# Attention: the products of weights with V one key tile at a time behind the scores

## The edit

The values of a head go out one key tile at a time: key tile 0 behind the scores of key tile 4, 1 behind those of 5, 2 and 3 behind the next head's scores 0, 4 behind 1, 5 behind 2, there ahead of `sums`. `s_pv` counts six per head in place of two, and what waits for it is renumbered.

```diff
@@ -388,7 +388,7 @@
                     fill_2(sp, h, n)
 
             def load_v(h):
-                wait(sp, s_pv, 2 * h - 2)
+                wait(sp, s_pv, KT * (h - 1))
                 sp.dma_start(V[h % 2], vP[h:h + 1].rearrange("o p (k d) -> p (o k) d", k=KT)).then_inc(ld_v[h % 2], 16)
 
             def load_w(m):
@@ -493,16 +493,15 @@
                     mm(PS[:, STB + g, 0:HALF], B2[t][:, at_k], A2[t][:, at_g],
                        start=False, stop=True).then_inc(s_st, 1)
 
-            def values(h, kts):
-
-                pe.wait_ge(s_exp, 2 * (KT * h + kts[-1]) + 2)
-                if kts[0] == 0:
+            def values(h, kt):
+
+                pe.wait_ge(s_exp, 2 * (KT * h + kt) + 2)
+                if kt == 0:
                     pe.wait_ge(ld_v[h % 2], 16 * (h // 2) + 16)
                     wait(pe, s_fin, h)
-                for kt in kts:
-                    for g in range(2):
-                        m = mm(PS[g * D:(g + 1) * D, PVB, 0:HALF + 1], V[h % 2][:, kt, :], PT[:, kt, g, :],
-                               start=(kt == 0), stop=(kt == KT - 1))
+                for g in range(2):
+                    m = mm(PS[g * D:(g + 1) * D, PVB, 0:HALF + 1], V[h % 2][:, kt, :], PT[:, kt, g, :],
+                           start=(kt == 0), stop=(kt == KT - 1))
                 m.then_inc(s_pv, 1)
 
             def sums(h):
@@ -546,19 +545,26 @@
                     products(h, kt)
                     if h == HEADS - 1 and kt in (1, 3):
                         hidden(0, 0, kt // 2, True)
+                    if kt == 0 and h > 0:
+                        values(h - 1, 2)
+                        values(h - 1, 3)
+                    if kt == 1 and h > 0:
+                        values(h - 1, 4)
                     if kt == 2:
                         if h > 0:
+                            values(h - 1, 5)
                             sums(h - 1)
-                            values(h - 1, (3, 4, 5))
                         if h + 1 < HEADS:
                             turn_maxima(h + 1)
-                values(h, (0, 1, 2))
+                    if kt > 3:
+                        values(h, kt - 4)
                 if h % 2 == 0 and h // 2 + 2 < PAIRS:
                     pe.wait_ge(s_mc, h + 2)
                     hashes(h // 2 + 2, RB)
             hidden(1, 1, 0, True)
             sums(HEADS - 1)
-            values(HEADS - 1, (3, 4, 5))
+            for kt in range(2, KT):
+                values(HEADS - 1, kt)
 
 
             def turn_ln(n, b, first):
@@ -756,7 +762,7 @@
             def attended(h):
 
                 p, c = h // 2, h % 2
-                dve.wait_ge(s_pv, 2 * h + 2)
+                dve.wait_ge(s_pv, KT * h + KT)
                 dve.tensor_copy(mu[:, c:c + 1], PS[:, PVB, HALF:HALF + 1]).then_inc(s_rec, 1)
                 dve.wait_ge(s_rec, 6 * h + 5)
                 for g in range(2):
@@ -1032,7 +1038,7 @@
             def weights_of(h, kt, g):
                 act.wait_ge(s_st, 2 * (KT * h + kt) + g + 1)
                 if h > 0 and g == 0:
-                    act.wait_ge(s_pv, 2 * h - 1 if kt < 3 else 2 * h)
+                    act.wait_ge(s_pv, KT * (h - 1) + kt + 1)
                     act.wait_ge(s_acc, (KT - 1) * (h - 1) + max(kt, 1))
                 fn(PT[:, kt, g, 0:HALF], PS[:, STB + g, 0:HALF], ACT.Exp, scale=SCALE).then_inc(s_exp, 1)
 
```

## What the kernel has to compute

```python
mask = q_bucket[:, :, :, None] == k_bucket[:, :, None, :]
scores = scale * np.matmul(q, k.transpose(0, 1, 3, 2))
scores = np.where(mask, scores, -1000000000.0)
scores = scores - np.max(scores, axis=-1, keepdims=True)
attn = np.exp(scores)
attn = attn / (np.sum(attn, axis=-1, keepdims=True) + 1e-09)
return np.matmul(attn, v).astype(np.float32)
# then _moe_ref (x @ w_in, softmax, layer norm, @ w_out) and _moe2_ref (top-1 of 8 experts)
```

## Where the time went without the edit

| | before |
|---|---|
| time, median of 3 | 663.95 us |
| span of the profiled execution | 661.9 us |
| TensorE busy | 582.4 us, 88% |
| VectorE / ScalarE / GpSimd busy | 402.9 / 259.1 / 269.0 us |
| chain that ended last, TensorE's share | 73% |
| `values` (line 504): 384 matmuls | 69.0 us busy, from 38.2 to 249.5 us |
| `products` (lines 492 and 493) | 75.4 and 67.0 us busy |

### One profiled run, no edit

One profiled execution on the slowest core, in us unless ns is written; L12 is line 12 of the kernel. 1 busy time (PEld: TensorE's weight loads), 2 busy tenths in 40 slices (PEclk: granted clock), 3 DMA queues, 4 the chain that ended last, 5 costly groups with the idle time before them and its releaser, 6 DMA issues.

```text
span 661.9 us, 9750 instructions
## 1 busy us (share of the span) xinstructions
PE 582.4 (88%) x2886; PEld 435.8 (66%) x2887; DVE 402.9 (61%) x557; ACT 259.1 (39%) x403; POOL 269.0 (41%) x188
## 2 busy tenths in 40 slices
PE   3789999999999999999999986019999999999994
PEld 1556565565556567888888874007887888888773
DVE  3748888898889557566656663633265465455511
ACT  1254546454545532222222243124245455464410
POOL 4378888788797963222422234630001000100101
PEclk9999999999999999999999997559999999999997
DMA  6789596696672003000000003377156655755400
GB/s 186 168 225 229 136 256 166 180 238 159 168 172 82 12 1 128 0 1 0 0 0 0 0 1 127 133 243 261 40 166 222 225 163 199 255 169 185 141 4 31
DMA packets 39266, 83.90 MB, mean 127 GB/s; under 512 B 7485, under 2 KB 10429, under 8 KB 39232
## 3 DMA queue, kind: packets, MB, share of 16 engines
q1 hardware_dynamic: 31376, 71.04, 36.1%
q10 hardware_dynamic: 5616, 6.12, 3.6%
q0 software_dynamic: 2240, 6.31, 2.5%
HBM read 52.09 MB, written 12.35 MB: 97 GB/s over the span
## 4 chain that ended last, share of the span: by engine, by line
PE 73%; ACT 5%; DVE 5%; issue 5%; DMA 4%; ACTq 3%; POOL 2%; SPq 2%; DVEq 0%; POOLq 0%
PE PS L504 9%; PE PS L492 5%; PE PS L663 4%; PE PS L665 4%; PE PS L664 4%; PE PS L472 4%; PE PS L493 4%; PE PS L644 4%; PE PS L645 4%; PE PS L646 4%; PE PS L577 3%; PE PS L579 3%; PE PS L578 3%; PE PS L535 3%; PE PS L537 3%
## 5 line engine op out<-in xcount | busy, mean ns | idle before, releaser
L1037 ACT ACTIVATE at_PT<-PS 128x384 f32<-128x384 f32 x192 | 85.0, 491 | 105.1 <-PE PS L493 104.5
L1250 POOL TENSOR_TENSOR at_acc<-at_acc,at_PT 128x768 f32<-128x768 f32 x64 | 107.9, 1687 | 10.5 <-ACT at_PT L1037 5.1
L962 DVE TENSOR_TENSOR at_W<-at_raw,at_W 128x2048 f32 (+1 forms) x30 | 67.8, 2289 | 68.1 <-ACT at_W L1105 65.3
L729 DVE TENSOR_REDUCE sb_nm<-PS 128x1 f32<-128x768 f32 x96 | 90.2, 955 | 23.3 <-PE PS L472 19.0
L1325 POOL DMA_INDIRECT out<-at_yb,sb_to x16 | 15.8, 985 | 204.5 <-DVE at_yb L974 204.5
L1105 ACT ACTIVATE at_W<-at_raw 128x2048 f32 (+1 forms) x32 | 60.1, 1909 | 57.6 <-issue 31.0
L492 PE MATMUL PS<-at_A,at_B 102*128 102x384 f32 x192 | 75.4, 393 | 7.8 <-ACT at_PT L1037 7.8
L504 PE MATMUL PS<-at_PT,at_V 128*64 128x385 f32 x384 | 69.0, 493 | 2.2 <-ACT at_PT L1037 2.2
L493 PE MATMUL PS<-at_A,at_B 128*128 128x384 f32 x192 | 67.0, 349 | 0.0
L1280 POOL TENSOR_TENSOR at_cn<-at_eb,sb_mv 128x1024 f32<-128x1024 f32 x12 | 22.7, 1894 | 108.8 <-DVE sb_mv L787 108.8
L472 PE MATMUL PS<-at_B,at_A 76*128 76x384 f32 x192 | 57.5, 388 | 6.8 <-DMA at_B<-at_HB 4.8
(11 more groups left out here) (154 smaller groups left out, 1096.2 us busy)
## 6 DMA issues: line engine op xcount, KB each, us to landing
at_raw<-w SPq DMA_DIRECT2D x32, 1024.0 KB, 5.6
at_A<-at_H SPq DMA_DIRECT2D x32, 192.0 KB, 2.6
at_B<-at_H SPq DMA_DIRECT2D x28, 192.0 KB, 3.7
rows_by_expert<-at_empty SPq DMA_DIRECT2D x19, 257.0 KB, 5.4
at_XS<-rows_by_expert ACTq DMA_DIRECT2D x17, 256.0 KB, 2.6
at_stg<-w_solu SPq DMA_DIRECT2D x16, 256.0 KB, 4.2
at_V<-vP SPq DMA_DIRECT2D x16, 192.0 KB, 3.9
at_Re<-qT SPq DMA_DIRECT2D x4, 384.0 KB, 5.0
```

The lines of the kernel that those rows point to most:

```text
L729: dve.tensor_reduce(nm[:, col:col + 1], slot(h, j), AX.XY, ALU.max, negate=True).then_inc(s_nm, 1)
L1037: fn(PT[:, kt, g, 0:HALF], PS[:, STB + g, 0:HALF], ACT.Exp, scale=SCALE).then_inc(s_exp, 1)
L1250: pool.tensor_tensor(total, PT[:, 0, :, 0:HALF] if kt == 1 else total, PT[:, kt, :, 0:HALF], ALU.add).then_inc(s_acc, 1)
```

## Measured

Run time went up by 9.1%.

The changed kernel takes 732.62 us (median of four executions, 722.92 to 745.32) against 663.84 us; the ratio is 1.0913 (1.0882 to 1.0943), or 60.6 us. The four took 722.92, 726.52, 738.73 and 745.32 us at a mean granted TensorE clock of 0.934, 0.929, 0.901 and 0.903; the ratio is taken from the two shorter ones, since the two longer ones ran in a slower state with a lower clock, and the profile is of the one of 726.52 us.

The account below looks back on a forecast made before the run. TensorE was taken to set the pace in attention, tied to VectorE through `s_fin`. Standing of 46 us, less 7 us of old waits and 5 us of shorter gaps, gave +34 us: 698 us, between 685 and 711 us.

Parts of the forecast that it names:

- The wait per head: TensorE stands about 3.3 us before the first value product in heads 1 to 14, waiting for `s_fin`: 46 us.
- What is given back: In attention, scores' waits for the exponentials (5.2 us) and the values' waits (2.0 us) nearly vanish: 7 us less.
- Shorter gaps of that kind inside the key tiles: Shorter TensorE waits inside attention's key tiles also shrink, giving 4 to 5 us more.
- the sum itself, 46 less 7 less 5: Over attention, TensorE's standing less the waits and shorter gaps given back: +34 us.
- The way to end on the other side: Other waits hold early and hash heads; freed exponentials offset the loop; time near 662 us; chances: faster 0.04, same 0.02.

## Review

### Why the direction was right and the size too small

The main cause is that the new order leaves TensorE too little to do between a head's sums of weights and the first product of weights with V of the next head. That product overwrites the bank that `attended` reads, and must wait until VectorE has inverted the sums and `attended` has read the bank (the signal `s_fin`), 6.35 us after the sums began. TensorE has 3.4 us of work left for that time and stands for the rest in 14 heads, 0.75 us ahead of the transposed maxima, a small product that reuses the bank of the sums, and 2.2 us (1.7 in the last of them) ahead of the product of weights with V; and in most of these heads its granted clock then falls. With VectorE's chain shortened by shorter reciprocals and nothing else changed, the new order takes 677.47 us in place of 724.7 (the mean of 722.92 and 726.52), while the order before takes 658.61 us with them. Moving only the older three key tiles ahead of the sums costs 19 us (683.53 us), moving only the first three forward 21 us (685.3 us).

The forecast was 698 us, 34 us over before: 46 us of standing, less 7 us of old waits, less 5 us of shorter gaps inside the key tiles, with nothing for the clock. Attention became 60.6 us longer, made up as follows.

- **The wait per head** was forecast as 3.3 us in one place, 46 us in all. It came in two, 10.5 us for the bank of the sums and 30.9 us for `s_fin`, 41.4 us in all. The first was not seen: before, the block of older values stood between the sums and the transposed maxima and hid it. It adds nothing to the loop, since it lies inside the same 6.35 us. So the mechanism was right, and the size 4.6 us too large.
- **What is given back**, 7 us of waits, was right in the main: over all of attention the scores' waits for the exponentials fell from 7.8 to 0.9 us. The other 2 us, waits of the values, were read as waits for exponentials, as their row has it; they vanish when VectorE's chain is shortened in the old order, so they were the wait for `s_fin` already (2.2 us over all heads) and became part of the new one. The net of all the waits is 42.3 (10.5, 30.9 and 0.9) less 10.0 (7.8 and 2.2), 32.3 us.
- **"Shorter gaps of that kind inside the key tiles may give 4 to 5 us more"** had the wrong sign. What is left of the loss beyond waits and clock is 60.6 - 32.3 - 21.5 = 6.8 us; with the short reciprocals, where the clock does not fall, the difference of 18.9 us less 11.3 us of waits leaves 7.6 us. A head read from sums to sums agrees: 15.89 us less its two waits (0.75 and 2.22) is 12.92 us, and before it was 12.46 us less 0.18, 12.28 us, so the same work takes 0.6 us more. One signal per key tile at the old places costs nothing (663.79 us), so it is the new places between scores that are paid. Which product loses how much there is not taken apart.
- **The step that failed** is the sum itself, 46 less 7 less 5: it priced TensorE's standing by its length alone and put the clock at nothing, without a reason. The clock fell. Cut into stretches of 2 us from 30 to 300 us, the sum of (1 - granted clock) x 2 us is 23.9 us in the changed trace, 1.7 us before. With the 2.2 us wait filled by products that compute nothing of use it is 0.0, and the kernel takes 703.07 us: 21.5 us, more than a third of the loss, were the clock's. Those 703 us lie in the forecast range of 685 to 711 us. The wrong sign inside the key tiles moved the sum by another 12 us (6.8 us lost in place of 5 won), of which some 7 us were made up by standing and old waits that came out better than forecast.
- **The way to end on the other side**, early heads held by loads and hash bits, did not come: a wait of 2.2 us is there from the second head on (at 53.96 us of the span).

How the clock's part looks on the timeline of TensorE in the changed kernel:

```profile
209.75 0.34 PE L493 MATMUL PS<-at_A,at_B 128*128 128x384 f32 x1
212.31 1.55 PE L503 MATMUL PS<-at_PT,at_V 128*64 128x385 f32 x4 [2.22 <-DVE at_xT L771]
...
214.92 0.52 PE L493 MATMUL PS<-at_A,at_B 128*128 128x384 f32 x1
...
215.92 0.87 PE L503 MATMUL PS<-at_PT,at_V 128*64 128x385 f32 x4
```

Behind the wait the value product of one key tile takes 1.55 us, and the next one, at 215.92, 0.87 us again. From 212 to 216 us the granted clock is 0.57 on average; the two levels are 2.4 and 1.2 GHz, and the products of 0.34 us take 0.52 us. Of the 14 waits of 1.7 to 2.2 us, 10 are followed by such a fall. The Trainium skill, "TensorE: Matmul & The Clock Gate", section "HAM oscillation — how this bites in real kernels", describes a loop that waits 3 to 5 us for data in each turn and so starts the next turn at half the clock. This trace agrees in kind, with falls behind most of the waits and none when they are filled; it differs in that the waits are shorter, 2.2 us, and that not each turn is hit: behind the wait that ended at 162.31 the granted clock stayed at 1.0 up to the next one.

### What to carry to other kernels

Before a product is moved ahead, find the buffer that it overwrites and the engine that frees it, and add up what is left to TensorE between the start of that chain and the product: work that looked like a delay (a block of older products behind the sums) was what covered the chain. Count all waits in that stretch together, as they share it. And where TensorE comes to stand in each turn of a loop, price the clock too: here the waits cost 32.3 us net and the lower clock behind them 21.5 us.

### What the runs showed of the hardware

With gaps of 0.75 and 2.2 us in each head the granted clock fell behind 10 of 14 of them, to 0.5 in the stretches of 2 us that lay wholly in a fall. Gaps of 0.75 and 1.0 us in each head, or of 1.4 us, did not bring it down from 52 to 300 us. The four executions with the gap lay between 722.92 and 745.32 us, those with the gap filled between 701.47 and 706.47 us; no run shows that the gaps make this spread. Extra work on TensorE, 117 products of no use, made the kernel 21.5 us faster.
